# Fused attention and two mixture-of-experts layers on one core: inputs laid out per partition, fewer transfers, later probabilities

## The diff under test

`kernel()` lays out every input so that all that one partition receives in one transfer lies in one piece: queries and keys together in `qk_t`, the nine overlapping value tiles in `v_n` (with the half tiles at its end joined), both weights of the first layer by unit, and the probabilities and `phi` by partition. A head's queries and keys are then one transfer in place of two, its values one in place of four, and the semaphore counts follow. The probabilities are loaded after the loop over the lead's heads and no longer inside it, ahead of the first w2. In the tail the five groups of combine-weight transposes move: group 0 ahead of the transposes of the hidden slots, groups 1 to 4 behind these, and no longer between the second-layer weight groups; they get five banks in place of three.

```diff
@@ -14,26 +14,28 @@
 P = 128
-def build(nc, q_t, k_t, v_n, probs, w1, w2, phi, m2w1, m2w2, out):
-    NPAIR, _, DH, S = q_t.shape
+def build(nc, qk_t, v_n, probs, w1, w2, phi, m2w1, m2w2, out):
+    NPAIR, _, _, S = qk_t.shape
+    DH = qk_t.shape[1] // 2
     H = 8
     B = NPAIR * 2 // H
     D = H * DH
     KD = D // P
     N = B * S
     NT = N // P
-    E, _, F = w1.shape
+    E, NQ, _, _ = w1.shape
+    F = m2w1.shape[2]
     E2 = m2w1.shape[0]
-    NS = phi.shape[1]
+    NS = phi.shape[1] // KD
     SPE = NS // E2
     WIN = 128
     SCALE = DH ** -0.5
@@ -64,8 +66,7 @@
     LEAD = STEPS + OUT_STEPS
     PR = (5, 2)
-    FQ = 256
-    NQ = F // FQ
+    FQ = F // NQ
     UNITS = E * NQ
     ALL_UNITS = PASSES * UNITS
     FT = FQ // P
@@ -146,9 +147,9 @@
             xT_lo = sb("xT_lo", [P, 2, NPROD, TB], F32R)
             with region():
-                q_odd, k_odd = sb("q_odd", [P, S]), sb("k_odd", [P, S])
+                qk_odd = sb("qk_odd", [P, 2, S])
                 v_odd = sb("v_odd", [P, LAST_TILE + 1, P])
-                q_odd_b, k_odd_b = sb("q_odd_b", [P, S]), sb("k_odd_b", [P, S])
+                qk_odd_b = sb("qk_odd_b", [P, 2, S])
                 v_odd_b = sb("v_odd_b", [P, LAST_TILE + 1, P])
             h_hi = sb("h_hi", [P, FT, NP], F32R)
             h_lo = sb("h_lo", [P, FT, NP], F32R)
@@ -159,8 +160,9 @@
             pT = [sb(f"pT{i}", [P, 3, P]) for i in range(2)]
             pr = [sb(f"pr{i}", [P, 2, BAND]) for i in range(PR[0])]
-            q_sb = [sb("q_a", [P, S]), q_odd, sb("q_b", [P, S]), q_odd_b]
-            k_sb = [sb("k_a", [P, S]), k_odd, sb("k_b", [P, S]), k_odd_b]
+            qk_sb = [sb("qk_a", [P, 2, S]), qk_odd, sb("qk_b", [P, 2, S]), qk_odd_b]
+            q_sb = [t[:, 0, :] for t in qk_sb]
+            k_sb = [t[:, 1, :] for t in qk_sb]
             v_sb = [sb("v_a", [P, LAST_TILE + 1, P]), v_odd, sb("v_b", [P, LAST_TILE + 1, P]), v_odd_b]
             xt = sb("xt", [P, 4, 2, TB])
@@ -517,7 +519,7 @@
         ps_x, ps_lt, ps_lg = (bank[3], bank[4]), (bank[5], bank[6]), (bank[7], bank[0])
         ps_gt, ps_gb = bank[1], bank[2]
         ps_sp, ps_st, ps_dt = bank[3], bank[4], bank[1]
-        ps_ct = (bank[7], bank[0], bank[2])
+        ps_ct = (bank[7], bank[0], bank[2], bank[5], bank[6])
         ps_e1, ps_ht, ps_e2 = (bank[5], bank[6]), (bank[3], bank[4]), bank[1]
         ps_out = (bank[5], bank[6], bank[7], bank[0])
         ps_idle = bank[4]
@@ -540,34 +542,25 @@
             def qk_load(p, n, w):
                 b = buf_of(p, n, w)
-                src = (p + w) * KD + head(p, n)
-                sp.dma_start(q_sb[b][:, :], q_t[src].rearrange("h d s -> (h d) s")).then_inc(s_qk[b], 16)
-                sp.dma_start(k_sb[b][:, :], k_t[src].rearrange("h d s -> (h d) s")).then_inc(s_qk[b], 16)
+                sp.dma_start(qk_sb[b][:, :, :], qk_t[(p + w) * KD + head(p, n)]).then_inc(s_qk[b], 16)
             def v_load(p, n, w):
                 b = buf_of(p, n, w)
-                vs = v_n[(p + w) * KD + head(p, n)]
-                vt = v_sb[b][:, 0:LAST_TILE, :].rearrange("p (t o) c -> p o t c", o=2)
-                for o in range(2):
-                    sp.dma_start(vt[:, o, :, :], vs[QS * o:QS * o + 4 * P, :].rearrange("(t p) c -> p t c", p=P)
-                                 ).then_inc(s_v[b], 16)
-                sp.dma_start(v_sb[b][0:QS, LAST_TILE, :], vs[QS * LAST_TILE:S, :]).then_inc(s_v[b], 16)
-                sp.dma_start(v_sb[b][QS:P, LAST_TILE, :], vs[0:QS, :]).then_inc(s_v[b], 16)
+                sp.dma_start(v_sb[b][:, :, :], v_n[(p + w) * KD + head(p, n)]).then_inc(s_v[b], 16)
             def w1_load(p, e, u):
                 sp.wait_ge(s_mm1, FROM + NPROD * unit(p, e, u) - NPROD)
                 sp.dma_start(w1_raw[u % 2][:, :, :],
-                             w1[e][:, u * FQ:(u + 1) * FQ].rearrange("(k p) n -> p k n", p=P)
+                             w1[e][u].rearrange("p (k n) -> p k n", k=KD)
                              ).then_inc(s_w1[u % 2], 16)
             def w2_load(p, e, u):
                 sp.wait_ge(s_mm2, FROM + NTP * unit(p, e, u) - NTP)
                 sp.dma_start(w2_raw[u % 2][:, :, :],
-                             w2[e][u * FQ:(u + 1) * FQ, :].rearrange("(k p) n -> p k n", p=P)
+                             w2[e][u].rearrange("p (k n) -> p k n", k=FT)
                              ).then_inc(s_w2[u % 2], 16)
             def freed_a(p, n):
@@ -602,8 +595,8 @@
                 if n == 2:
                     w1_load(0, 0, 1)
                 if n == 3:
-                    sp.dma_start(prob[:, :, :], probs.rearrange("(t p) e -> p t e", p=P)).then_inc(s_pin, 16)
                     w2_load(0, 0, 0)
+            sp.dma_start(prob[:, :, :], probs.rearrange("p (t e) -> p t e", t=NT)).then_inc(s_pin, 16)
             def attention_loads(p, n, second):
@@ -650,7 +643,7 @@
                 with sp.Fori(0, E - 1) as e:
                     expert(p, e, False)
                 if p + 1 == PASSES:
-                    sp.dma_start(phi_sb[:, :, :], phi.rearrange("(k p) s -> p k s", p=P)).then_inc(s_pre, 16)
+                    sp.dma_start(phi_sb[:, :, :], phi.rearrange("p (k s) -> p k s", k=KD)).then_inc(s_pre, 16)
                 expert(p, E - 1, True)
             for n in range(EARLY, len(GROUPS)):
@@ -1055,7 +1048,7 @@
                 n = LOG_G[g]
                 act.wait_ge(s_ct, g + 1)
                 act.activation(cT[:, 4 * g:4 * g + n, :],
-                               ps_ct[g % 3][:, 0:n * P].rearrange("p (t c) -> p t c", t=n),
+                               ps_ct[g][:, 0:n * P].rearrange("p (t c) -> p t c", t=n),
                                ACT.Copy).then_inc(s_cta, 1)
             for t in range(0, NT, 2):
@@ -1388,7 +1381,7 @@
                 ps_s = score_banks(a, lead)
                 for w, at in ((0, 0), (1, FIRST_B[p])):
                     if a == at:
-                        pe.wait_ge(s_qk[buf_of(p, n, w)], 32 * loads_of(p, n, w))
+                        pe.wait_ge(s_qk[buf_of(p, n, w)], 16 * loads_of(p, n, w))
                 pe.wait_ge(s_neg, FROM + (place(n, a) - 1 if lead else pair_place(n, a)))
                 if not lead:
                     pe.nop(nofuse=True)
@@ -1438,7 +1431,7 @@
                 for w, at in ((0, 0), (1, FIRST_B[p])):
                     if a == at:
-                        pe.wait_ge(s_v[buf_of(p, n, w)], 64 * loads_of(p, n, w))
+                        pe.wait_ge(s_v[buf_of(p, n, w)], 16 * loads_of(p, n, w))
                 ps_o = out_bank(n, a) if lead else PAIR_OUT
                 if is_first(p, a):
                     w = PLAN[p][a][0][0]
@@ -1647,10 +1640,8 @@
                 ins.then_inc(s_lg, 1)
             def combine_transposes(g):
-                if g >= 3:
-                    pe.wait_ge(s_cta, g - 2)
                 for i in range(LOG_G[g]):
-                    ins = pe.transpose(ps_ct[g % 3][:, i * P:(i + 1) * P],
+                    ins = pe.transpose(ps_ct[g][:, i * P:(i + 1) * P],
                                        c_parts[:, 4 * g + i, :].bitcast(F32), ident[:, :])
                 ins.then_inc(s_ct, 1)
@@ -1702,6 +1693,9 @@
                         ins.then_inc(s_hid, 1)
                 if n < 7:
                     ins.then_inc(s_e1, 1)
+            pe.wait_ge(s_chi, 2)
+            pe.wait_ge(s_clo, 1)
+            combine_transposes(0)
             for c in range(2):
                 pe.wait_ge(s_h2, c + 1)
                 for i in range(4):
@@ -1709,15 +1703,12 @@
                     ins = pe.transpose(ps_ht[c][:, i * P:(i + 1) * P],
                                        h2.rearrange("q (k p f) -> q k f p", p=P, f=2)[:, k, f, :], ident[:, :])
                 ins.then_inc(s_ht, 1)
+            for g in range(1, 5):
+                combine_transposes(g)
             pe.wait_ge(s_htc, 2)
             for n in range(8, 16):
                 _, r, k = GROUPS[n]
                 pe.wait_ge(s_ws[n], 32 if group_slot(n) is slot_logit else 16)
-                if n == 9:
-                    pe.wait_ge(s_chi, 2)
-                    pe.wait_ge(s_clo, 1)
-                if 9 <= n < 14:
-                    combine_transposes(n - 9)
                 for f in range(2):
                     if n == 15 and f == 1:
                         pe.wait_ge(s_last, 16)
@@ -1749,9 +1740,18 @@
         return np.ascontiguousarray(x.transpose(0, 1, 3, 2)).reshape(B * H // 2, 2, DH, S)
     v_pairs = np.ascontiguousarray(v.reshape(B * H // 2, 2, S, DH).transpose(0, 2, 1, 3)).reshape(B * H // 2, S, 2 * DH)
+    tiles = [v_pairs[:, t:t + P] for t in range(0, S - DH, DH)]
+    tiles.append(np.concatenate([v_pairs[:, S - DH:], v_pairs[:, :DH]], axis=1))
+    E, D, F = moe_w1.shape
+    U = 256
+    NT = B * S // P
     arrays = {
-        "q_t": transposed_pairs(q), "k_t": transposed_pairs(k), "v_n": v_pairs,
-        "probs": moe_domain_probs, "w1": moe_w1, "w2": moe_w2, "phi": moe2_phi,
```

(6 more changed lines are left out.)

## What the kernel has to compute

```python
def _attn_ref(q, k, v):
    scores = scale * np.matmul(q, k.transpose(0, 1, 3, 2))
    mask = (rel >= 0) & (rel < 128)
    scores = np.where(mask, scores + bias[None], -1000000000.0)
    attn = softmax over keys of scores
    return np.matmul(attn, v)

def _moe_ref(x, domain_probs, w1, w2):
    p = domain_probs / (domain_probs.sum(-1, keepdims=True) + 1e-09)
    for e in range(4):
        h = np.maximum(x @ w1[e], 0.0)
        out += p[:, e:e + 1] * (h @ w2[e])

def _moe2_ref(x, phi, w1, w2):
    logits = x @ phi
    d = softmax of logits over the 2304 tokens; slot_input = d.T @ x
    for e in range(8):
        h = np.maximum(slot_input[e] @ w1[e], 0.0)
        slot_out[e] = h @ w2[e]
    c = softmax of logits over the 32 slots
    return c @ slot_out

x = _attn_ref(q, k, v) as (2304, 512)
return _moe2_ref(_moe_ref(x, ...), ...)
```

## Baseline

| | before |
|---|---|
| median of 3 executions | 958.58 us (957.15 to 959.55) |
| profiled execution | 958.94 us, its span 957.2 us |
| TensorE matmul busy | 932.4 us, 97% of the span |
| DVE, ACT, POOL busy | 563.7, 455.3, 626.2 us |
| the chain that ended last | PE 86%, POOL 5%, issue 3%, SPq 2%, DVE 2%, ACT 1%, DMA 1% |
| PE busy from 80 to 877 us | 796.08 of 797.00 us |
| transfers issued until 18.7 us | 28 instructions, one behind the other on SyncE's queue |
| `prob<-probs`, then `w_raw<-w` (w2), then `k_a<-k_t` | issued at 35.34 (1.22 us on the queue), 36.59 (2.52 us) and 39.67 us |
| bytes moved, packets | 117.69 MB in 88979 packets; under 512 B 7264, under 2 KB 59488 |
| DMA rate 909 to 935 us | 381 to 430 GB/s, then 0 from 937 us |

### One profiled run, no edit

How to read it: one execution, slowest core, us unless ns; L and a number is a source line. 1 busy time by engine, 2 the same in 40 slices (tenths; PEclk the granted TensorE clock), 3 DMA queues, 4 the chain that set the end, 5 groups by cost and what they waited for, 6 DMA issues and landing times.

```text
span 957.2 us, 18462 instructions
## 1 busy us (share of the span) xinstructions
PE 932.4 (97%) x6003; PEld 783.5 (82%) x6003; DVE 563.7 (59%) x1111; ACT 455.3 (48%) x1024; POOL 626.2 (65%) x560
## 2 busy tenths in 40 slices
PE   8899999999999999999999999999999999999995
PEld 5577888888888888888888888989898989897532
DVE  5756665565565675665665655766555565655602
ACT  6754544554554674554554454654344444433312
POOL 5867667766769886667667679896666666651000
PEclk9999999999999999999999999999999999999998
DMA  9914224224233233232242221223232424147896
GB/s 288 262 38 142 69 64 142 68 71 134 68 88 119 70 100 108 70 115 91 68 126 79 69 88 45 88 67 121 79 129 68 131 66 134 44 153 282 336 399 236
DMA packets 88979, 117.69 MB, mean 123 GB/s; under 512 B 7264, under 2 KB 59488, under 8 KB 88928
## 3 DMA queue, kind: packets, MB, share of 16 engines
q1 hardware_dynamic: 88928, 117.04, 37.8%
HBM read 112.30 MB, written 4.72 MB: 122 GB/s over the span
## 4 chain that ended last, share of the span: by engine, by line
PE 86%; POOL 5%; issue 3%; SPq 2%; DVE 2%; ACT 1%; DMA 1%; DVEq 0%; POOLq 0%; ACTq 0%
PE banks L1563 40%; PE banks L1544 34%; PE banks L1725 2%; PE banks L1404 1%; PE banks L1698 1%; PE banks L1454 1%; PE banks L1467 1%; PE banks L1434 1%; POOL pr L724 1%; PE banks L1622 1%; POOL xt L785 1%; DMA k_a<-k_t 1%; POOL ws_lo L755 1%; PE banks L1738 1%; POOL h_lo L775 0%
## 5 line engine op out<-in xcount | busy, mean ns | idle before, releaser
L1215 DVE SCALAR_TENSOR_TENSOR acc<-banks,prob,acc 128x512 f32<-128x512 f32 x288 | 215.4, 748 | 201.3 <-PE banks L1563 200.5
L1563 PE MATMUL banks<-w_hi,h_hi 128*128 128x512 f32 x576 | 228.6, 397 | 0.2 <-POOL h_lo L775 0.2
L1563 PE MATMUL banks<-w_hi,h_lo 128*128 128x512 f32 x576 | 228.4, 396 | 0.0
L1563 PE MATMUL banks<-w_lo,h_hi 128*128 128x512 f32 x576 | 227.2, 394 | 0.0
L775 POOL TENSOR_TENSOR h_lo<-c,h_hi 128x384 fp32r<-128x384 f32 x141 | 150.8, 1085 | 103.9 <-ACT c L967 103.8
L755 POOL TENSOR_TENSOR ws_lo<-w_sum,ws_hi 128x1024 fp32r<-128x1024 f32 x47 | 115.6, 2459 | 64.2 <-ACT ws_hi L941 64.2
L965 ACT ACTIVATE h_hi<-c 128x384 fp32r<-128x384 f32 x141 | 73.3, 520 | 151.0 <-PE banks L1563 82.7
L1544 PE MATMUL banks<-xT_hi,ws_hi 128*128 128x384 f32 x376 | 126.1, 335 | 1.8 <-DVE u L1202 1.3
L1563 PEld LDWEIGHTS banks<-w_hi,h_lo 128*128 128x128 f32 x576 | 107.9, 187 | 23.3
L1544 PE MATMUL banks<-xT_lo,ws_hi 128*128 128x384 f32 x376 | 126.5, 336 | 0.0
L1544 PE MATMUL banks<-xT_hi,ws_lo 128*128 128x384 f32 x376 | 125.9, 335 | 0.0
(11 more groups left out here) (195 smaller groups left out, 1542.2 us busy)
## 6 DMA issues: line engine op xcount, KB each, us to landing
w_raw<-w SPq DMA_DIRECT2D x96, 512.0 KB, 4.1
slot_w<-m2w SPq DMA_DIRECT2D x4, 2048.0 KB, 11.9
early<-m2w SPq DMA_DIRECT2D x12, 512.0 KB, 5.7
early<-m2w SPq DMA_DIRECT2D x3, 2048.0 KB, 12.2
v_a<-v_n SPq DMA_DIRECT2D x20, 256.0 KB, 5.4
v_b<-v_n SPq DMA_DIRECT2D x20, 256.0 KB, 4.7
q_a<-q_t SPq DMA_DIRECT2D x10, 288.0 KB, 4.5
k_a<-k_t SPq DMA_DIRECT2D x10, 288.0 KB, 5.3
```

The costliest lines, as they stand in the source:

```text
L1215: dve.scalar_tensor_tensor(acc[:, tile, :], ps_y[tt % 2][:, :], prob[:, tile, bass.ds(e, 1)], acc[:, tile, :], ALU.mult, ALU.add).then_inc ...
L1563: ins = pe.matmul(ps_y[tt % 2][:, :], hh[:, f, tt * P:(tt + 1) * P], wp[u % 2][:, f, :], start=m == 0, stop=m == 3 * FT - 1)
```

## A guess before measuring

The prediction took late transfers and the lowered clock to bound the lead, and TensorE's own work the tail: 3.2 + 1.5 + 2.1 = 6.8 us, giving 951.8 us, range 948.8 to 955.4.

## On the chip

Run time stayed within half a per cent, down by 0.48%.

The changed kernel takes 953.66 us (median of 5 executions, 952.91 to 954.05) against 958.58 us (957.15 to 959.55): 4.92 us less, a ratio of 0.9952 with a 95% interval from 0.9939 to 0.9965. It is faster by 0.5%. The profiled executions took 952.91 and 958.94 us; the first is the fastest of its set and the second is above its median, so the two traces are 6.1 us apart and not 4.9.

The account below looks back on a forecast made before the run.

Parts of the forecast that it names:

- Both waits for keys go, 3.2 us.: Lead: TensorE's waits for keys of 2.1 us and 1.1 us both vanish, worth 3.2 us.
- The probabilities and the number of instructions are to blame.: Lead: transfers are late through six instructions per head and window, and probabilities in 2304 16-byte pieces ahead of fifth head's keys.
- The clock comes back, 1.5 us.: Lead, 44.7 to 50.7 us: the granted clock no longer drops to 0.63 and 0.81; at most 2.1 us, counted 1.5 us.
- GpSimd leaves room for this much and not more.: Lead: GpSimd, busy 4.55 and 3.69 us of two 6 us stretches, leaves room for about the clock's gain, not more.
- The layout of the weights is worth nothing between lead and tail.: End of lead to tail: TensorE is busy without a gap, waits for no transfer, so the weights' new layout gains nothing.
- The tail gives 2.1 us, since the last weights just allow it.: Tail: 2.7 us of combine transposes move into waits, about 0.6 left over, 2.1 us gained; last weights land just in time.

## Looking back

### Why the prediction was right in direction and its gain too large

The measured outcome is 4.92 us less (958.58 to 953.66 us); the prediction had 951.8 us in a range of 948.8 to 955.4. The main cause is in the lead: the keys of the fifth head came late, TensorE stood still 2.13 us, and it then ran nearly 6 us at half clock, 3.9 of the 6.1 us between the two traces. Moving only the probabilities behind the lead's loads took this away, ended the expert passes 3.77 us earlier in the trace and gave 955.11 us against 956.84 us for the kernel before on the same chip. That is 1.73 us in the median, probably because the kernel before does not lose the whole 3.9 us in every execution. The rest comes from the third head's keys, which the new transfers bring in time, and from the tail (1.1 us).

- **"Both waits for keys go, 3.2 us."** Right. TensorE's waits of 1.07 us (third head) and 2.13 us (fifth head) are both absent after. The first is not touched by the probabilities: with them moved alone it stayed, 1.33 us. The new transfers of queries, keys and values took it away, as it was also absent with the probabilities put back. The lead's step at the third head came 1.54 us earlier; the 0.4 us beyond the wait stood already at 12 us (12.15 and 11.75 us for the same scores) and is a difference between executions: the kernel with only the probabilities moved had 11.69 us.
- **"The probabilities and the number of instructions are to blame."** Right in part: they do not add up, and the number of instructions is not to blame by itself. With the probabilities back in 16-byte pieces ahead of the fifth head's keys, the otherwise changed kernel took 953.52 us and waited only 0.38 us, since its queue reached that point 4.3 us earlier. So for the long wait the place of the probabilities or the new transfers, either is enough. Few instructions with small pieces took 953.88 us and six instructions with larger pieces 953.70 us, and in both the third head's wait was absent. These were timed on another chip than the changed kernel's 953.66 us, but the traces agree: the expert passes end at 872.68, 872.22 and 873.27 us in these three, against 872.31 us, and the last of them was already 1 us behind at the third head's scores, without a wait for keys on the way. So of fewer instructions and larger pieces, too, either is enough to remove the third head's wait; the prediction named only the first.
- **"The clock comes back, 1.5 us."** Right mechanism, a little small. From the fifth head's first score step to its last one in the lead took 51.91 - 44.66 = 7.25 us at a granted clock of 0.50 most of the time, and 46.36 - 40.91 = 5.45 us at 1.00: 1.8 us; with the probabilities moved alone 5.23 us. The Trainium skill, "TensorE: Matmul & The Clock Gate", section "HAM oscillation — how this bites in real kernels", tells of this pattern, in which a wait for a transfer makes the work behind it start at the low clock, in an example with waits of 3 to 5 us. The trace agrees with the pattern and not with that length: the clock went from 1.00 to 0.50 around a standstill of 2.13 us, and in another execution of the same lead around one of 1.25 us. Yet one of 1.33 us ahead of the third head's scores, with only the probabilities moved, left it at 1.00, so the length of the wait alone does not tell.
- **"GpSimd leaves room for this much and not more."** Right. It is busy all of 42 to 54 us after, TensorE's waits for it grew from 0.4 to 1.6 us, and of the 5.55 us gained by the fifth head's end 0.55 us were lost again by the end of the expert passes. The lead gave 5.0 us in the traces against 4.7 foretold.
- **"The layout of the weights is worth nothing between lead and tail."** Right. TensorE is busy 791.35 of the 792.31 us from 80 us to the tail after (796.39 of 797.31 before), and 84883 packets in place of 32659 gave the same time. The Trainium skill, "DMA: Bandwidth & Descriptors", section "Rules for kernel authors", advises to coalesce many small transfers into one large one. The rate in the lead agrees with it: with pieces of the same size, two transfers in place of six went with 342 in place of 298 GB/s from 6 to 12 us, and larger pieces with 406 GB/s. The time does not follow the last step (953.88 us at 342 GB/s), as in neither trace a wait for keys is left behind the first.
- **"The tail gives 2.1 us, since the last weights just allow it."** This step failed. The prediction put 2.7 us of combine transposes into the standstill ahead of the second-layer weights, less 0.6 us that would not fit, and took the last weights to land near 936 us and to be used near 936.6. The tail gave 1.10 us; with its part of the change alone, 1.14 us. TensorE's own part would have given more than foretold: without the last transfer the tail was 77.16 us, 2.73 us shorter than before. Of the transposes 0.76 us did not fit, but the second-layer matmuls, no longer broken into six pieces, took 13.91 us in place of 14.65 us, a term that the sum did not have. The last 1 MB of second-layer weights, though, is usable only 60.1 us after the tail begins (932.38 - 872.31), which is 937.4 us on the time axis of before (877.31 + 60.07), and not 936 us. Near 936 us the DMA rate of before falls off, as these two rows show (PE busy, PEld, DVE, ACT, POOL, granted clock, DMA share, GB/s), and the prediction had taken that for the landing:

```profile
935.00:936.00 1.00, 1.00 (x12) 0.26 (x8) 0.00 (x0) 0.00 (x0) 0.00 (x0) 1.00 0.62 217
936.00:937.00 1.00, 1.00 (x16) 0.39 (x12) 0.00 (x0) 0.00 (x0) 0.00 (x0) 1.00 0.07 27
```

  TensorE now waits 1.37 us for these weights; without that transfer the tail was 1.63 us shorter than with it (78.79 us) and the kernel took 951.29 us. So the tail went from bound by TensorE to bound by its last transfer.
- **The sum.** The sum foretold was 3.2 + 1.5 us in the lead and 2.1 us in the tail, 6.8 us. The traces give 5.0 + 1.1 = 6.1 us, the medians 4.9; less the tail's 1.1 us that leaves 3.8 us for the lead, against 4.7 foretold. That the lead's terms look nearly right in the traces is in part luck with the trace that was read. The lead of before varies from one execution to the next: its executions range over 957.15 to 959.55, 954.92 to 959.37 and 955.00 to 960.71 us, and in two profiled ones the expert passes ended at 877.31 and 874.95 us, with waits of 2.13 and 1.25 us. The prediction read one trace from the long side of that spread (958.94 us). Of the 21 executions of the kernel before on one chip, the 7 shortest (954.92 to 955.40 us) had a mean granted clock of 0.996 to 0.997 and the 7 longest (958.32 to 959.37 us) one of 0.993 to 0.995, so the spread goes with the low clock; what makes the keys later in one execution than in another stays open. The kernels with the new transfers stay within 952.25 and 954.3 us: the change removes most of the spread as well.

### What to carry to other kernels

A transfer that is late by two microseconds can cost four, when the clock falls behind it (2.13 us of wait and 1.8 us of slower work here); look at the granted clock microsecond by microsecond behind every wait of TensorE. When TensorE's work is moved out of a stretch that ends on streamed weights, compare the moment at which the last semaphore is seen with the new moment of use before counting the gain; the last transfer takes over as the bound. And where a wait varies from one execution to the next, a single trace tells its size only within that spread.

### What the runs showed of the hardware

- Around a standstill of TensorE of 1.25 us in the lead the granted clock fell, in one execution, to 0.50 for about 3.4 us; around one of 2.13 us, for about 6.8 us. One of 1.33 us ahead of the third head's scores left it at 1.00.
- The queue of SyncE is held by what was issued ahead: the instruction for a 512 KB weight took 0.43 us in the changed kernel, and 4.89 us when it stood right behind the probabilities in 2304 pieces of 16 bytes, though these are only 36 KB (2.52 and 1.50 us in two executions with the transfers of before).
- From 6 to 12 us the core moved 298 GB/s before, 324 GB/s with six instructions per head and window in pieces of 1 to 2.3 KB, 342 GB/s with two instructions in pieces of 512 to 2304 bytes, and 406 GB/s with two instructions in pieces of 4 KB and more.
- The release of TensorE comes behind the fall of the DMA rate: after the change the core moved 111 GB/s from 930 to 931 us and 41 GB/s in the next microsecond, and the semaphore of the last weights let TensorE go at 932.4 us.
